# Sliding-window attention feeding a gated two-layer network: the attention output is laid out by VectorE block turns and a pass through memory in place of TensorE transposes

**Profiler page.** The page is one execution under the profiler, slowest core; times in us unless marked ns, Lnnn a source line. Parts: engine busy times, 40 slices in busy tenths (PEclk is TensorE's granted clock), DMA queues, the critical chain, the costliest instruction groups (busy, mean ns, idle before and its releaser), DMA issues.

```text
span 1175.9 us, 33885 instructions
## 1 busy us (share of the span) xinstructions
PE 1159.9 (99%) x13860; PEld 1079.6 (92%) x13860; DVE 814.3 (69%) x1359; ACT 662.4 (56%) x1273; POOL 676.1 (57%) x441
## 2 busy tenths in 40 slices
PE   7999999999999999999999999999999999999998
PEld 6899999999999999999999999999999999999997
DVE  7867667676766767767677676767667677676664
ACT  4555555565555555555555555555555565556554
POOL 5791864909459193672928639095590936829200
PEclk9999999999999999999999999999999999999999
DMA  6101010010100101010010100101001010100000
GB/s 188 48 23 62 23 62 0 21 60 21 60 0 30 52 21 60 21 47 13 21 60 21 49 11 21 60 21 60 0 21 60 21 60 18 48 16 13 14 14 15
DMA packets 12230, 42.32 MB, mean 36 GB/s; under 512 B 1199, under 2 KB 5295, under 8 KB 10283
## 3 DMA queue, kind: packets, MB, share of 16 engines
q1 hardware_dynamic: 12203, 41.93, 10.1%
HBM read 29.34 MB, written 12.58 MB: 36 GB/s over the span
## 4 chain that ended last, share of the span: by engine, by line
PE 95%; DVE 2%; DMA 1%; ACT 1%; SPq 1%; issue 0%; DVEq 0%; ACTq 0%
PE sums L580 33%; PE work L544 16%; PE sums L583 15%; PE work L558 13%; PE work L559 9%; PE work L545 7%; DMA w_in_raw<-moe_w_in_dram 1%; PE work L509 1%; DVE g_lo L391 1%; DVE w_in L438 0%; ACT g_hi L296 0%; DVE work L386 0%; DVE w_out L444 0%; DVE w_exp L366 0%; ACT w_in L333 0%
## 5 line engine op out<-in xcount | busy, mean ns | idle before, releaser
L580 PE MATMUL sums<-w_out,g_hi 64*128 64x384 f32 x4096 | 630.5, 354 | 5.1 <-DVE g_lo L391 4.5
L583 PE MATMUL sums<-w_out,g_lo 64*128 64x192 f32 x4096 | 537.3, 247 | 0.0
L386 DVE SCALAR_TENSOR_TENSOR work<-relu,work 128x512 f32<-128x512 f32 x512 | 331.3, 693 | 264.1 <-ACT relu L291 263.1
L291 ACT ACTIVATE relu<-work 128x512 f32<-128x512 f32 x512 | 279.3, 601 | 342.7 <-PE work L559 339.5
L580 PEld LDWEIGHTS sums<-w_out,g_hi 64*128 64x128 f32 x4096 | 413.0, 184 | 24.7 <-issue 3.1
L583 PEld LDWEIGHTS sums<-w_out,g_lo 64*128 64x128 f32 x4096 | 418.7, 187 | 0.0
L296 ACT CAST g_hi<-work 128x512 fp32r<-128x512 f32 x512 | 301.0, 588 | 79.4 <-DVE work L386 76.8
L391 DVE TENSOR_TENSOR g_lo<-work,g_hi 128x512 fp32r<-128x512 f32 x512 | 330.4, 688 | 14.3
L198 POOL TENSOR_TENSOR pool_acc<-pool_acc,pool_prod 128x768 f32<-128x768 f32 x155 | 291.3, 1879 | 0.0
L191 POOL TENSOR_TENSOR pool_acc<-x_in,w_soft 128x768 f32<-128x768 f32 x31 | 48.8, 1576 | 416.0 <-DVE w_soft L380 404.0
L196 POOL TENSOR_TENSOR pool_prod<-x_in,w_soft 128x768 f32<-128x768 f32 x155 | 242.4, 1564 | 0.0
(11 more groups left out here) (56 smaller groups left out, 940.4 us busy)
## 6 DMA issues: line engine op xcount, KB each, us to landing
x_in<-x_dram SPq DMA_DIRECT2D x15, 1344.0 KB, 6.0
out_dram<-out_stage SPq DMA_DIRECT2D x32, 384.0 KB, 2.8
w_raw<-weight_gen_dram SPq DMA_DIRECT2D x16, 224.0 KB, 3.0
w_out_raw<-moe_w_out_dram SPq DMA_DIRECT2D x1, 1152.0 KB, 13.7
x_in<-x_dram SPq DMA_DIRECT2D x2, 384.0 KB, 5.4
w_in_raw<-moe_w_in_dram SPq DMA_DIRECT2D x1, 768.0 KB, 8.3
w_in_raw<-moe_w_in_dram SPq DMA_DIRECT2D x2, 384.0 KB, 10.3
w_out_raw<-moe_w_out_dram SPq DMA_DIRECT2D x1, 384.0 KB, 5.9
```

The lines of the kernel that those rows point to most:

```text
L291: nc.scalar.activation(t.relu[:, m % 2, :], t.work[m % BANKS][:], ACT.Relu, bias=3.0).then_inc(s.relu_ready, 1)
L386: nc.vector.scalar_tensor_tensor(bank[:], t.relu[:, m % 2, :], 6.0, bank[:], ALU.min, ALU.mult).then_inc(s.gated, 1)
L580: nc.tensor.matmul(t.sums[n][:, 0:2 * D], t.g_hi[rows, m % G_SLOTS, n * P:(n + 1) * P], t.w_out[rows, j, :], start=(j == 0 and part == 0), ...
L583: ins = nc.tensor.matmul(t.sums[n][:, D:2 * D], t.g_lo[rows, m % G_SLOTS, n * P:(n + 1) * P], t.w_out[rows, j, 0:D], start=False, stop=las ...
```

**Old kernel.**

| | before |
|---|---|
| median of 3 runs (range) | 1181.51 us (1181.5 to 1182.99) |
| span of the profiled execution | 1175.9 us |
| TensorE matmul busy | 1159.9 us, 99% |
| VectorE busy | 814.3 us, 69% |
| ScalarE busy | 662.4 us, 56% |
| GpSimd busy | 676.1 us, 57% |
| chain that ended last | TensorE 95%, VectorE 2%, ScalarE 1%, DMA 1% |
| granted TensorE clock | full or nearly, in all 40 slices |
| DMA, mean over the span | 36 GB/s |
| TensorE matmuls that transpose attention (line 509) | 372 |

**Computes.**

```python
batch, seq, d_model, kernel_size, n_heads = 4, 4096, 192, 7, 8
w = np.exp(weight_gen - weight_gen.max(-1, keepdims=True))      # (4, 4096, 8, 7)
w = w / (w.sum(-1, keepdims=True) + 1e-9)
x_pad = zeros of 6 tokens before each sequence, then x
x_unf = x_pad[:, s + k, :] as (b, s, k, head, 24)
a = np.einsum('bshk,bskhg->bshg', w, x_unf).reshape(16384, 192)
h = a @ w_in                                                    # (16384, 2048)
g = h * np.clip(h + 3.0, 0.0, 6.0) / 6.0
out = g @ w_out                                                 # (16384, 192)
```

**Modification.**

- `TA` and `TB` go: a round is 32 slots, all tiles. TensorE transposes only the first half of the first round.
- GpSimd's last addition leaves the result in `pool_acc`. VectorE turns it with `nc.vector.transpose`, which transposes each 32 x 32 block within a 128 x 128 piece (`turn`): six pieces a half.
- One DMA writes a half's turned pieces (384 KB) to a tensor in the chip's memory; four loads for the first 128 features and four for the other 64 bring them back, in rows of 128 floats (512 bytes), with features on partitions (`move`). `x_hi` and `x_lo` read the result in SBUF.
- A partition's run of tokens now belongs to sequence `p // 32`, not `p % 4`, so that x and the window weights are loaded in four DMAs each and the output of a half stored in four.
- Attention runs a round further ahead; the softmax for round q + 2 stands at duos 12 to 15 of round q. `G_SLOTS` is 8 and not 6.

```diff
-TA, TB = "TA", "TB"
-GROUP_SLOTS = list(range(12)) + [TA, TB] + list(range(12, TILES))
-SLOTS = len(GROUP_SLOTS)
-ROUND = 2 * SLOTS
+ROUND = 2 * TILES
 BANKS = 4
-G_SLOTS = 6
+G_SLOTS = 8
 DUOS = ROUND // 2
+HALF_DUOS = TILES // 2
 FIRST_DUO = 2
-SHIFT_AT, EXP_AT, SUM_AT, SCALE_AT = 2, 3, 4, 5
+FIRST_SHIFT_AT, FIRST_EXP_AT, FIRST_SUM_AT, FIRST_SCALE_AT = 2, 3, 4, 5
+SHIFT_AT, EXP_AT, SUM_AT, SCALE_AT = 12, 13, 14, 15
+TURN_EARLY_AT, TURN_REST_AT = (7, 15), (8, 16)
+EARLY_BLOCKS = (range(0, 3), range(0, 2))
+REST_BLOCKS = (range(3, 6), range(2, 6))
+HI_AT, LO_AT = (12, 5), (13, 6)
...
 # SyncE
+    def move(q, half, first=False):
+        sp.wait_ge(s.block_turned, blocks_turned(q, half))
+        sp.dma_start(dram.turned[half], t.turned[:, half, :]).then_inc(s.spilled[half], 16)
+        sp.wait_ge(s.spilled[half], 16 * q + 16 * half)
+        for f in range(BLOCKS):
+            if f < A_BLOCKS:
+                sp.dma_start(t.moved[f * FB:(f + 1) * FB, half, 0:N],
+                             turned_in_dram(half, f, 0, QUADS, 1)).then_inc(s.moved[half], 16)
+                continue
+            for odd in range(2):
+                row = odd * DB + (f - A_BLOCKS) * FB
+                sp.dma_start(t.moved[row:row + FB, half, N:N + N // 2],
+                             turned_in_dram(half, f, odd, QUADS // 2, 2)).then_inc(s.moved[half], 16)
...
+    load_next_weights(0)
+    load_next_x(0)
+    move(0, 1, first=True)
...
+    with sp.Fori(1, PAIRS - 3) as q:
+        move(q + 1, 0)
+        store(q, 0)
+        load_next_x(q + 1)
+        load_next_weights(q + 2)
+        move(q + 1, 1)
+        store(q, 1)
...
 # ScalarE
+    def x_hi(q, half):
+        act.wait_ge(s.moved[half], halves_moved(q, half))
+        nc.scalar.copy(t.xt_a[:, half, 0, :], moved_a(t, half)).then_inc(s.xt_hi_ready, 1)
         for odd in range(2):
+            nc.scalar.copy(block_b(t, half, odd, odd), moved_b(t, half, odd)).then_inc(s.xt_hi_ready, 1)
...
+        if d == HI_AT[1]:
+            x_hi(q, 1)
+        if d == HI_AT[0] and not last:
+            x_hi(q + 1, 0)
...
 # VectorE
+    def turn(q, half, blocks):
+        dve.wait_ge(s.attn_ready, attended(q, half))
+        for f in blocks:
+            nc.vector.transpose(t.turned[:, half, f * P:(f + 1) * P],
+                                block_of(t, half, f)).then_inc(s.block_turned, 1)
...
         gate(q, 2 * d)
         gate(q, 2 * d + 1)
         g_lo(q, 2 * d)
         g_lo(q, 2 * d + 1)
+        if d == LO_AT[1]:
+            x_lo(q, 1)
+        if first and d == FIRST_SUM_AT:
+            turn(0, 1, range(BLOCKS))
+            softmax_sum(1)
...
+        for half in range(2):
+            if d == TURN_EARLY_AT[half]:
+                turn(q + 1, half, EARLY_BLOCKS[half])
+            if d == TURN_REST_AT[half]:
+                turn(q + 1, half, REST_BLOCKS[half])
+        if d == LO_AT[0]:
+            x_lo(q + 1, 0)
...
 # TensorE
-        if not is_tile(2 * d):
-            pe.wait_ge(s.attn_ready, 4 * q + 2 * (d // HALF_DUOS) + 2)
-            pe.sem_inc(s.attn_taken, 1)
-            transpose_columns(1 - slot(2 * d)[0], t.work[2 * d % BANKS:2 * d % BANKS + 2], range(0, 3))
-            return
+        if d % HALF_DUOS == 0:
+            pe.wait_ge(s.xt_lo_ready, inputs_split(q, d // HALF_DUOS))
         for i, (upper, lower) in enumerate(zip(products(2 * d, 0), products(2 * d + 1, 1))):
```

More of the change, by code:

```diff
@@ L73, in parts_after @@
     if second_fill:
[L74 to L78, removed]
+        return {1: [(recent, 1)], 2: [(before, 1), (recent, 1), (new, 0)]}.get(h, [(recent, 1), (new, 0)])
+    return {2: [(before, 0), (recent, 0)]}.get(h, [(before, 1), (recent, 0)])
 def turns_before(q, d, second_fill):
@@ L87, in skipped, with inputs_split, blocks_turned, attended @@
 def skipped(m, last):
-    return last and (m >= ROUND or (m >= SLOTS and not is_tile(m)))
+    return last and m >= ROUND
 def tiles_done(q, m):
-    return 2 * TILES * q + sum(is_tile(i) for i in range(m + 1))
+    return ROUND * q + m + 1
 def duos_filled(q, d):
     return tiles_done(q, 2 * d + 1) // 2
[L102 to L114, removed]
+def inputs_split(q, half):
+    return 3 * (2 * q + half + 1)
+def blocks_turned(q, half):
+    return BLOCKS * (2 * q + half)
+def attended(q, half):
+    return 2 * q + half
+def stores(q, half):
+    return 16 * GT * q + 16 * GT * (QUADS - 1) * half
+MOVES = A_BLOCKS + 2 * (BLOCKS - A_BLOCKS)
+def halves_moved(q, half):
+    return 16 * MOVES * (q + half)
 def x_loads(q):
-    return 16 * X0_DMAS + 16 * q
+    return 16 * X0_DMAS + 16 * B * q
 def f32(ap):
@@ L199, in attend @@
     eng.wait_ge(step, steps + ATTN_STEPS)
-    for out, c0, c1 in ((t.attn_a, 0, DA), (t.attn_b, DA, D)):
-        eng.tensor_tensor(by_token(out[:, half, :], c1 - c0), by_token(accs[:, half, :], D)[:, :, c0:c1],
-                          by_token(prods[:, (K - 1) % 3, :], D)[:, :, c0:c1], ALU.add).then_inc(ready, 1)
+    eng.tensor_tensor(acc, acc, prod[(K - 1) % 3], ALU.add).then_inc(ready, 1)
 def sync_program(nc, sp, dram, t, s):
@@ new lines, in load_next_x, with load_next_weights @@
+    def load_next_x(q):
+        sp.wait_ge(s.attn_ready, attended(q, 1))
+        for b in range(B):
+            sp.dma_start(t.x_in[b * RUNS:(b + 1) * RUNS, :],
+                         sequence_in_dram(dram.x, D, b, q * PAIR_X + PAIR_X - HALO * D,
+                                          (TOKENS + HALO) * D)).then_inc(s.x_loaded, 16)
+    def load_next_weights(q):
+        sp.wait_ge(s.w_shifted, q + 1)
+        for b in range(B):
+            sp.dma_start(t.w_raw[b * RUNS:(b + 1) * RUNS, :],
+                         sequence_in_dram(dram.window_weights, HK, b, (q + 1) * (RUNS * TOKENS * HK),
+                                          TOKENS * HK)).then_inc(s.w_loaded, 16)
@@ new lines, in turned_in_dram @@
+    def turned_in_dram(half, f, quad, count, step):
+        return bass.AP(dram.turned.tensor, half * P * GT * D + quad * FB * GT * D + f * P,
+                       [[GT * D, FB], [step * FB * GT * D, count], [1, P]])
+    def move(q, half, first=False):
[11 more added lines that the diff above has]
+                             turned_in_dram(half, f, odd, QUADS // 2, 2)).then_inc(s.moved[half], 16)
@@ new lines, in store_first, with store_second @@
+    def store_first():
+        sp.wait_ge(s.out_staged, GT)
+        sp.dma_start(in_dram(dram.out, D, 0, GT * D), t.out_stage[:, 0, :]).then_inc(s.stored[0], 16)
+    def store_second():
+        sp.wait_ge(s.out_staged, 2 * GT)
+        for n in range(GT):
+            for a in range(QUADS):
+                start = (GT + n + a * TOKENS * FB // B) * D
+                sp.dma_start(bass.AP(dram.out.tensor, start, [[TOKENS * D, FB // B], [S * D, B], [1, D]]),
+                             t.out_stage[n * FB:(n + 1) * FB, 1, a * D:(a + 1) * D]).then_inc(s.stored[1], 16)
@@ L258, in sync_program @@
-    for half in range(2):
-        sp.wait_ge(s.stored[half], 16 * PAIRS + 16)
+        for n in range(GT):
+            start = (half * GT + n) * D + q * PAIR_X
+            sp.dma_start(bass.AP(dram.out.tensor, start, [[TOKENS * D, RUNS], [S * D, B], [1, D]]),
+                         t.out_stage[n * FB:(n + 1) * FB, half, :]).then_inc(s.stored[half], 16)
+    sp.sem_inc(s.stored[0], 16 * (GT - 1))
+    sp.wait_ge(s.tap_ready, K)
+    load_next_weights(0)
+    load_next_x(0)
+    move(0, 1, first=True)
@@ new lines, in sync_program @@
+    load_next_weights(1)
+    move(1, 0)
+    store_first()
+    load_next_x(1)
+    load_next_weights(2)
+    move(1, 1)
+    store_second()
+    with sp.Fori(1, PAIRS - 3) as q:
[5 more added lines that the diff above has]
+        store(q, 1)
+    move(PAIRS - 2, 0)
+    store(PAIRS - 3, 0)
+    load_next_x(PAIRS - 2)
+    move(PAIRS - 2, 1)
+    store(PAIRS - 3, 1)
+    move(PAIRS - 1, 0)
+    store(PAIRS - 2, 0)
@@ L262, in gpsimd_program @@
+    move(PAIRS - 1, 1)
+    store(PAIRS - 2, 1)
+    store(PAIRS - 1, 0)
+    store(PAIRS - 1, 1)
+    for half in range(2):
+        sp.wait_ge(s.stored[half], stores(PAIRS, half))
 def gpsimd_program(nc, pool, t, s):
@@ L273, in gpsimd_program, with attend_round @@
     attend(nc.gpsimd, t, t.pool_prod, t.pool_acc, 1, s.pool_step, 0, s.attn_ready)
-    with pool.Fori(1, PAIRS) as q:
+    def attend_round(q, first=False):
+        pool.wait_ge(s.w_soft_ready, q + 1)
+        pool.wait_ge(s.x_loaded, x_loads(q))
         for half in range(2):
[L276 to L279, removed]
+            if half == 1:
+                pool.wait_ge(s.xt_lo_ready, inputs_split(q - 1, 1))
+            if not first or half == 1:
+                pool.wait_ge(s.block_turned, blocks_turned(q - 1, half))
             attend(nc.gpsimd, t, t.pool_prod, t.pool_acc, half, s.pool_step,
                    ATTN_STEPS * (2 * q + half - 1), s.attn_ready)
+    attend_round(1, first=True)
+    with pool.Fori(2, PAIRS) as q:
+        attend_round(q)
 def scalar_program(nc, act, dram, t, s):
```

(86 more changed lines are left out.)

65 lines of the change are left out of this document (24 added, 41 removed).

**Predicted.** TensorE, busy 99% of the span, was taken as the bound, so work leaving its stream shortens the kernel. Sum: 1181.5 - 19 + 1 + 5 + 1 = 1169.5 us; predicted 1169 us, range 1160 to 1180.

**After the run.** Change in run time: -0.45%.

| | before | after |
|---|---|---|
| median (range), 5 runs each | 1182.62 us (1181.5 to 1182.99) | 1176.45 us (1176.06 to 1177.42) |
| ratio, 95% interval | | 0.9955 [0.9944, 0.9966] |
| span of the profiled execution | 1175.9 us | 1174.3 us |
| TensorE matmul busy | 1159.9 us | 1148.9 us |
| VectorE busy | 814.3 us | 852.9 us |

The kernel is 0.45% faster, about 6 us, half of what was forecast. The profiled execution of the kernel before was one of its shorter ones (a span of 1176.0 us goes with a time of 1178 us in a timed run, and others of the same kernel took up to 1188), so the two spans differ by 1.6 us and the medians by 6.2.

The account below looks back on a forecast made before the run.

Parts of the forecast that it names:

- 19 us gained on TensorE: TensorE's stream: 31 sets of twelve transposes leave it, at about 0.31 us per six and 0.6 us a set, saving 19 us.
- 5 us lost once in the first round: First round, step 5: ScalarE waits for the moved blocks and holds up the next tiles' relu, an estimated 5 us once.
- 1 us lost to VectorE's split: VectorE's 1.5 us split of the second half's input, now directly before the fill needing it, adds 1 us over the kernel.
- 1 us at the end: End of the kernel: four output DMAs in place of one add about 1 us.
- The x load ahead of the store: First round: the next x load, 6.0 us, is ahead in the same queue, so the moved data comes late.
- Work beside TensorE: VectorE, 69% busy, fits twelve block turns a round, 0.2 to 0.5 us each, into its gaps; steady memory traffic is hidden.
- The way through memory: Store of 384 KB and eight loads: 8 to 12 us with issues, hidden in a steady round's 18 us, not the first.
- the way to a slower kernel: Loads over 18 us stop ScalarE 1 us in each of 31 halves: 1199 us; slower by over 0.2% had chance 0.08.

**Why the prediction was half right.**

The forecast was 1169 us: 19 us gained on TensorE, 5 us lost once in the first round, 1 us lost to VectorE's split, 1 us at the end. Measured was 1176.45 us against 1182.62, a gain of 6 us where 12.5 had been forecast. The direction and the place of gain and loss were right. The loss in the first round was sized far too low, and the gain on TensorE had the wrong mechanism.

**The main cause of the outcome.** In the steady part the change is worth 14.8 us: between the first half's sums and the last but one, a half takes 35.30 us and took 35.79. In the first round it costs 13.4 us: the first sums leave at 78.07 us and left at 64.72 in the trace of before, with TensorE nearly idle from 56 to 66 us (2.1 us busy of the ten from 55 to 65) and at a granted clock of 0.50 from 60 to 70 us. These sizes hold for the two traces, whose spans differ by 1.6 us. The medians differ by 6.2 us: the kernel before varies by 4 us and more from run to run, and only shorter executions of it were traced. If what the longer ones lose lies in the first round, the change costs about 9 us there; if it lies in the steady part, the change gains up to 4 us more there. No trace shows which.

**The step that failed: the 5 us set down once for the first round, in which ScalarE waits for the moved blocks and holds up the relu of the next tiles.** Measured were 13.4 us between the traces. ScalarE's own wait was well sized, 5.4 us. The x load ahead of the store, which the forecast counted in, cost little in the changed kernel: the loads began 3.2 us behind the store, and 2.3 us in a steady round. What the step missed were three things behind the wait.
- VectorE needs GpSimd's next attention at step 7 of the first round (after its work on the eighth duo), and this ran from 52.1 to 74.3 us; VectorE stood 5.8 us for it. With only ScalarE's wait taken away the kernel took 1178.05 us, no gain, and that wait grew to 9.1 us. With the turns alone put later it took 1175.38 us, with both 1173.31 us against the changed kernel's 1176.45.
- VectorE's split of the second half's input took 5.1 us and not 1.55. With GpSimd kept at rest during it, it took 1.55 us, though the kernel as a whole then took 1189.05 us, since VectorE waited 18.8 us for the later attention. The prediction took its 1.5 us from rows in which one operand came from PSUM; the change moves it to SBUF, where the other operand already is.
- TensorE, nearly idle from 55 us on, had a granted clock of 0.50 from 60 to 70 us. The prediction had no term for that.

With the added work left out of the steady rounds alone, the kernel took 1176.08 us, as much as with it. With these handovers of the first round taken away as well, it took 1169.24 us, and one wait of 5.4 us for GpSimd was left in it. The handovers of the first round are thus worth 6.8 us, nearly all of the 7.5 us between forecast and result. Of the kernels that keep the result right, the fastest (both waits taken away, the second half turned a step earlier and stored ahead of the x load, and a softmax subtraction moved behind GpSimd's attention) took 1171.26 us, 0.988 of the kernel before.

**The gain on TensorE: 19 us forecast, 15.6 measured** (14.8, and 0.8 in the last half: 32.4 us against 33.2). It was priced as 31 sets of twelve transposes at 0.3 us for six, read off the timeline. But with the transposes alone left out of the kernel before, the time was 1179.75 us, a ratio of 0.9992, and a half still took 35.79 us: they stood in gaps of 0.34 and 0.31 us from start to start between two groups of products, open anyway, where 0.09 us is usual. The gain comes from removing the slot with its two gaps (0.25 + 0.22 us longer than usual), and is 0.49 us a half. So the mechanism in the prediction (transposes leave the stream) was wrong. That its size was near is luck: the stretch read off for the transposes was that of the gap in which they stood.

**Work beside TensorE: right.** With turns, store, loads and both copies left out of the steady rounds a half took 35.33 us, the same as with them (35.30). The 1 us set aside for the split was not needed. The way through memory takes about 7.8 us in a steady round (store issued at 324.2 us, last load issued by 330.2, and 1.8 us to landing), just below the 8 to 12 forecast, and far below the 18 there were. So the way to a slower kernel that the prediction named, a stall in each half because this takes over 18 us, did not come about.

**The end: nearly right (1 us forecast).** From the last sums to the end of the span it is 4.9 us after and 4.3 before. The 0.6 us between them go with the four stores in place of one; no run tried the stores alone.

**What to carry to other kernels.**

Price the first round apart from the steady one: a longer pipeline that is free in each later round has to be filled once, and here that took back 9 to 13 of 15 us. When a stall is found, look for the chain that ends just behind it before sizing what its removal brings; here taking away one of the two waits alone brought nothing or 1 us, and both together 3 us. And price an instruction by leaving it out, since one that stands in a gap costs nothing.

**What the runs showed of the hardware.**

- VectorE instructions with two operands in SBUF were held up beside GpSimd's instructions: a subtraction of 0.62 us took 6.89 us through four GpSimd instructions of 1.5 to 1.8 us, and a split of 1.55 us took 5.1 (and 1.55 again with GpSimd at rest). Gating, with one operand in PSUM, kept its 1.29 us a pair beside the same GpSimd work, and so did the block turns (0.2 us apart), with one input. The Trainium skill, "SBUF — State Buffer", section "Who interferes with whom", says that a VectorE instruction with two SBUF inputs contends with a GpSimd one that reads SBUF. The trace agrees; it shows besides that the wait can outlast several GpSimd instructions that follow on each other, until GpSimd paused for 0.08 us.
- A store of 384 KB landed 2.3 us after its issue in steady rounds, 7.4 us when issued right behind an x load of 1.3 MB in the same queue, and 6.7 us with that x load issued in another engine's queue from 2.4 us earlier on. Loads of 64 KB landed in 1.9 us, and in 6.5 us right behind that x load.
- Eight small loads cost SyncE about 0.45 us each to issue, 3.6 us in all, more than the 1.9 us in which one lands.
- A 128 x 128 float32 piece was turned in 32 x 32 blocks in 0.28 us (mean of one), and six in a row took 1.27 us.
- Where two groups of products met on TensorE with no fill between them, the next started 0.31 to 0.34 us behind the last one and not 0.09, and six 64-row transposes in each such gap cost nothing that shows: 35.79 us a half with them and without.
- TensorE's granted clock was 0.50 (its lower level, 1.2 GHz) from 60 to 70 us, after 2.1 us of work in the ten from 55 to 65; it was back at 0.88 in 70 to 75 and at 1.00 from 75 us on.
